# Attention and two MoE layers in one kernel: the x split ahead of the g split, the last y block copied later, the last output block in two halves

## The diff under test

Three places are edited. In tiles 1 to 7, VectorE splits x (at f = 5, 9, 13, 15) before it splits the previous g block, where it did so after the split of g and of the weight combination. At the joint of the two stages, the fourth y block of the last tile is copied by VectorE after the fourth quad of the second stage and no longer after the first, and its store, with the wait for all y stores, stands behind the loads of the second streamed quad. At the end, the last output block is no longer computed together with the third one, but after it, in two halves of 256 columns, each with its own PSUM bank, copy and store.

```diff
-            def store_y(t):
-                for d in range(KT):
+            def store_y(t, blocks_of_y):
+                for d in blocks_of_y:
...
-            store_y(NT - 1)
+            store_y(NT - 1, range(KT - 1))
             for i in range(N1, N1 + RAW):
                 load_weights(i)
-            for i in range(3):
-                sp.wait_ge(y_stored[i], 16 * Y_SLOT.count(i) * NT)
...
                     if t == 0 and c == 1:
+                        store_y(NT - 1, [KT - 1])
+                        for i in range(3):
+                            sp.wait_ge(y_stored[i], 16 * Y_SLOT.count(i) * NT)
                         for i in range(N1 + RAW, len(blocks)):
                             load_weights(i)
-                for b in range(TB):
+                for b in range(TB if t < NT - 1 else TB - 1):
                     sp.wait_ge(out_copied, TB * t + b + 1)
                     sp.dma_start(out[t, b], stage[:, b % 2]).then_inc(out_stored[b % 2], 16)
-            for i in range(2):
-                sp.wait_ge(out_stored[i], 16 * NT * TB // 2)
+            for half in range(2):
+                cols = slice(HALF * half, HALF * half + HALF)
+                sp.wait_ge(out_copied, NT * TB + half)
+                sp.dma_start(out[NT - 1, TB - 1, :, cols], stage[:, 1, cols]).then_inc(out_stored[1], 16)
+            sp.wait_ge(out_stored[0], 16 * 2 * NT)
+            sp.wait_ge(out_stored[1], 16 * (2 * NT + 1))
...
-                for pair in ((0, 1), (2, 3)):
+                for pair in ((0, 1), (2, 3)) if t < NT - 1 else ((0, 1), (2,)):
...
             for t in range(NT):
                 max_tile(t)
+            for half, ps in enumerate((out_ps[3], out_ps[0])):
+                cols = slice(HALF * half, HALF * half + HALF)
+                pe.wait_ge(*((c12_done, QUADS * NT - 1), (out_copied, TB * (NT - 1) + 1))[half])
+                for m in range(MB):
+                    tok = slice(P * (TB - 1), TOK)
+                    mm = product(ps[:, 0:HALF], m_hi[:, m, tok], m_lo[:, m, tok],
+                                 w2_hi[:, m, cols], w2_lo[:, m, cols], m == 0, m == MB - 1)
+                mm.then_inc(out_ready, 1)
...
-                for b in range(TB):
+                for b in range(TB if t < NT - 1 else TB - 1):
                     copy_out(t, b)
+            act.wait_ge(out_stored[1], 16 * (2 * NT - 1))
+            for half, ps in enumerate((out_ps[3], out_ps[0])):
+                act.wait_ge(out_ready, NT * TB + half)
+                nc.scalar.copy(stage[:, 1, HALF * half:HALF * half + HALF], ps[:, 0:HALF]).then_inc(out_copied, 1)
...
+                    if not first and not last and f in SPLIT_AT:
+                        split_x(t + 1, SPLIT_AT[f], 1 - slot, att_ps)
                     if f == 0 and not first:
                         split_g(t - 1, FB - 1)
...
-                    if not last and f in SPLIT_AT:
+                    if first and f in SPLIT_AT:
                         split_x(t + 1, SPLIT_AT[f], 1 - slot, att_ps)
...
-                    if t == 0 and q_ == 0:
+                    if t == 0 and q_ == 3:
                         copy_y(NT - 1, 3)
```

More of the change, by code:

```diff
@@ L329, in tile @@
                     if f == 1:
-                        store_y(t - 1)
+                        store_y(t - 1, range(KT))
                     if not last and f in BURST_AT:
```

## The computation

```python
# attention in chunks of 64 tokens, 8 batches x 8 heads x 576 tokens x 64
scores = scale * np.matmul(q_c, k_c.transpose(0, 1, 2, 4, 3))
scores = scores - np.max(scores, axis=-1, keepdims=True)
attn = np.exp(scores)
attn = attn / (np.sum(attn, axis=-1, keepdims=True) + 1e-09)
x = np.matmul(attn, v_c)          # then reshaped to 4608 tokens x 512
...
h = x @ w_in                      # 512 x 2048
g = np.maximum(h, 0.0) + np.log1p(np.exp(-np.abs(h)))
y = g @ w_out                     # 2048 x 512
...
h = np.maximum(np.maximum(y @ w1, y @ w2), y @ w3)   # 512 x 768 each
out = h @ w_out2                  # 768 x 512
```

## Where the time went without the edit

| quantity | value |
|---|---|
| median of 3 runs | 1408.98 us (1405.33 to 1409.13) |
| profiled execution, own time | 1405.13 us |
| profiled execution, span | 1403.4 us |
| PE busy | 1380.1 us (98%) |
| DVE busy | 957.9 us (68%) |
| ACT busy | 736.4 us (52%) |
| chain that ended last | PE 83%, DVE 10%, ACT 3%, issue 2%, DMA 1% |
| mean granted TensorE clock | 0.998 of full speed |

### Its profile

One profiled execution on the slowest core, in us unless ns is written; L12 is line 12 of the kernel. 1 busy time (PEld: TensorE's weight loads), 2 busy tenths in 40 slices (PEclk: granted clock), 3 DMA queues, 4 the chain that ended last, 5 costly groups with the idle time before them and its releaser, 6 DMA issues.

```text
span 1403.4 us, 25589 instructions
## 1 busy us (share of the span) xinstructions
PE 1380.1 (98%) x9842; PEld 1202.2 (86%) x9842; DVE 957.9 (68%) x1727; ACT 736.4 (52%) x1410; POOL 83.8 (6%) x82
## 2 busy tenths in 40 slices
PE   6999999999999999999999999999999999999999
PEld 4888888888888888888888888999999999999998
DVE  6877888888888888788887666646446464554633
ACT  5666565656565666566665665433344443444432
POOL 6750000000000000000000000300000000000000
PEclk9999999999999999999999999999999999999999
DMA  7422112112131221211211437835546354454532
GB/s 248 136 75 84 61 68 83 53 61 91 45 107 60 69 83 53 84 68 61 91 46 38 150 113 279 268 122 165 178 138 194 130 173 155 153 180 144 166 128 90
DMA packets 89689, 164.72 MB, mean 117 GB/s; under 512 B 9952, under 2 KB 9952, under 8 KB 89568
## 3 DMA queue, kind: packets, MB, share of 16 engines
q1 hardware_dynamic: 89568, 163.09, 34.8%
HBM read 127.66 MB, written 35.39 MB: 116 GB/s over the span
## 4 chain that ended last, share of the span: by engine, by line
PE 83%; DVE 10%; ACT 3%; issue 2%; DMA 1%; SPq 0%; DVEq 0%
PE pair L456 18%; PE pair L457 18%; PE pair L458 18%; PE pair L562 9%; PE pair L565 9%; PE pair L564 9%; DVE gsum L1052 2%; DVE expo L1047 2%; DVE gsum L1055 2%; DVE probs_t L942 1%; PE pair L507 1%; ACT g_hi L718 1%; PE pair L474 1%; DVE g_lo L954 1%; DMA y_scratch<-stage 1%
## 5 line engine op out<-in xcount | busy, mean ns | idle before, releaser
L562 PE MATMUL pair<-t_hi,res_win 128*128 128x256 f32 x882 | 243.8, 276 | 4.0 <-DVE best L1094 2.1
L565 PE MATMUL pair<-t_lo,res_win 128*128 128x256 f32 x882 | 243.6, 276 | 0.0
L564 PE MATMUL pair<-t_hi,res_win 128*128 128x256 f32 x882 | 243.5, 276 | 0.0
L456 PE MATMUL pair<-x_hi,win_hi 128*128 128x512 f32 x576 | 229.2, 398 | 0.0
L458 PE MATMUL pair<-x_lo,win_hi 128*128 128x512 f32 x576 | 225.0, 391 | 0.0
L457 PE MATMUL pair<-x_hi,win_lo 128*128 128x512 f32 x576 | 224.9, 390 | 0.0
L456 PE MATMUL pair<-g_hi,wout_hi 128*128 128x512 f32 x576 | 224.1, 389 | 0.0
L457 PE MATMUL pair<-g_hi,wout_lo 128*128 128x512 f32 x576 | 224.1, 389 | 0.0
L458 PE MATMUL pair<-g_lo,wout_hi 128*128 128x512 f32 x576 | 224.1, 389 | 0.0
L718 ACT CAST g_hi<-gsum 128x512 fp32r<-128x512 f32 x144 | 89.4, 621 | 229.1 <-DVE gsum L1055 229.0
L562 PEld LDWEIGHTS pair<-t_hi,res_win 128*128 128x128 f32 x882 | 165.6, 188 | 5.0 <-issue 2.3
(11 more groups left out here) (113 smaller groups left out, 2296.7 us busy)
## 6 DMA issues: line engine op xcount, KB each, us to landing
res_win<-w_scratch SPq DMA_DIRECT2D x273, 256.0 KB, 3.4
w_scratch<-combo SPq DMA_DIRECT2D x63, 256.0 KB, 2.0
y_scratch<-stage SPq DMA_DIRECT2D x36, 256.0 KB, 2.2
y_raw<-y_scratch SPq DMA_DIRECT2D x36, 256.0 KB, 4.1
out_dram<-stage SPq DMA_DIRECT2D x36, 256.0 KB, 2.0
q_sb<-q_dram SPq DMA_DIRECT2D x34, 256.0 KB, 2.9
k_sb<-k_dram SPq DMA_DIRECT2D x34, 256.0 KB, 3.1
v_sb<-v_dram SPq DMA_DIRECT2D x34, 256.0 KB, 3.5
```

The source lines that it names most:

```text
L456: pe.matmul(ps, w_hi, x_hi_, start=start, stop=False)
L562: pe.matmul(ps, hi, t_hi[:, i, kt], start=opens and kt == 0, stop=False, skip_group_check=True)
L564: pe.matmul(ps, lo, t_hi[:, i, kt], start=False, stop=False, skip_group_check=True)
L565: mm = pe.matmul(ps, hi, t_lo[:, i, kt], start=False, stop=kt == 1, skip_group_check=True)
```

## Measured

About level: a run takes 0.43% less time than it did.

| | before | after |
|---|---|---|
| median | 1409.06 us (10 runs) | 1402.38 us (10 runs) |
| range | 1404.64 to 1411.84 | 1399.21 to 1404.88 |
| profiled execution, own time | 1405.13 us | 1402.66 us |
| profiled execution, span | 1403.4 us | 1400.9 us |
| chain that ended last | PE 83%, DVE 10%, ACT 3% | PE 95%, DVE 2%, ACT 1% |

The ratio is 0.9957 with a 95% interval of 0.9941 to 0.9972, which is 6.1 us of 1409.06; the two medians lie 6.7 us apart. That the kernel is faster is clear. By the ratio it is faster by 0.43%, but the interval ends at 0.28%, just short of the bound of 0.3%.

A forecast was written before the change was run, and what follows sets the result against it. TensorE, busy 1380.1 of 1403.4 us, sets the time; only its idle moments can be won. Savings of 2.1, 3.1 and 0.3 us sum to 5.5: 1399.6 against the profile, 1403.5 against the median; predicted 1403.0 us, range 1399.0 to 1406.5.

The forecast's parts named there:

- the bound of 0.3%: Whole kernel: the prediction's line between faster and within; faster by over 0.3% was given 0.60, within 0.36, slower 0.04.
- Step one: Tiles 1 to 7: x split first fits VectorE's idle time, ending TensorE's 0.3 us wait per tile; 2.1 us less.
- Step two: Joint: VectorE's 7.07 us stand before the last y copy goes, and TensorE's waits shrink; 3.1 us less together.
- the wait of 2.1 us for a maximum: Joint: TensorE waits for a maximum that VectorE computes late, behind the last y copy; all 2.1 us were to go.
- the term for streamed weights: Joint: loads asked for 2 to 3 us sooner, but wanted 2.1 us sooner; 1 us counted of TensorE's 2.0 us wait.
- Step three: End: a 256-column copy and half-size store follow the last matmul, while 18 matmuls become 36 narrower; 0.3 us less.
- The way to a slower time: Joint: full DMA queue delivers streamed weights later, TensorE waits some 5 us more than it saves, 1410 us; slower: 0.04.

## Afterwards

### Why the prediction was right on the time and wrong on one place

**Main cause, shown.** The kernel got faster (ratio 0.9957, 0.9941 to 0.9972, 6.7 us by the medians) because TensorE, which is busy 98% of the span, lost idle time in two places. With the joint's edit alone (the last y block copied by VectorE behind the fourth quad, and stored behind the second streamed quad's loads) the ratio was 0.9967 (0.9957 to 0.9978), 4.7 us of 1409.35, or 3.4 us by the medians, with the stretch at the joint 57.2 us against 60.2 to 61.6 in the five profiles with the old order there. With the order of the splits alone it was 0.9988 (0.9976 to 0.9999), 1.7 us, and 2.6 us less in the trace. With the end alone it was 1.0002 (0.9990 to 1.0015). The product of the three ratios is 0.9957. By the medians the three gains are 5.3 us of the 6.7. So within their intervals the parts simply add up; that the product agrees to the last digit is chance.

**Step one, x split ahead of g: right in kind, the place wrong, the size a little low.** The prediction said that the last attend of each tile waits 0.3 us for the split of x, and that the split fits into the 0.69 us in which VectorE waits for ScalarE's rounding. The second half is what the trace after shows: x_lo runs at 709.64 us, right behind the g sum, and g_lo at 710.40. But the waiting attend is the second of four, at f = 6, not the last. The change moved all four splits, so that the wrong place cost the forecast nothing: that was luck. Moving the split at f = 13 alone left seven waits of 2.1 us in all (727.3 us for tiles 1 to 8, 727.2 before); moving the one at f = 5 alone gave 724.8, nearly the 724.6 of all four. The reading had taken its VectorE rows from f = 13 of tile 7 and the waits from a total, and had not matched the two: the attend behind those rows starts 0.57 us after its split, the one at f = 6 only 0.14 us. The term was put at 2.1 us and measured 2.6 in the traces (1.7 us in timed runs, whose interval of 0.1 to 3.4 takes in both). The waits of these seven tiles were 2.0 us as the trace counts them, which is from the modelled end of the matmul before. From start to start, the last matmul and the attend stood 0.67 us apart before (709.45 to 710.12) and 0.32 after (711.17 to 711.49); in each of the seven tiles the difference is 0.35 to 0.37 us, 2.5 us in all.

**Step two, the joint: right in kind, a little undersized, with the queue's part too small.** The prediction counted the wait of 2.1 us for a maximum in full. Of the 2.0 us for streamed weights it counted 1 us, because it had their loads asked for 2 to 3 us sooner and wanted 2.1 us sooner: 3.1 us together. The waits fell from 4.1 to 0.4 us, so the term for streamed weights was 1.6 us and not 1. Measured from the first split of t of the last tile, the loads were issued 20.8 us behind it before (877.30 less 856.49) and 14.1 us after (871.91 less 857.83): 6.7 us sooner, not 2 to 3, because the queue no longer stood at the fourth y store. The joint took 3.3 us less between the two profiles (60.2 to 56.9); with the joint's edit alone the kernel took 3.4 us less by the medians and 4.7 by the ratio (by its interval 3.1 to 6.1).

The prediction had no term for the clock, and a loss by it at the joint came and went. Of the five profiles with the old order there, three showed a granted clock of 0.90 to 0.93 over 20 us (joint 60.4, 61.3 and 61.6 us), and two, that of the kernel before among them, 1.00 (60.2 and 61.0 us). With the splits alone, for example, the joint had one wait of 2.8 us, 1.3 us less waiting than before, and still took 60.4 us. Behind that wait its windows were (busy us of PE, PEld, DVE, ACT and POOL with the number of instructions, then clock, DMA share and GB/s):

```profile
878.00:880.00 2.00, 2.00 (x10) 2.00 (x11) 1.72 (x4) 0.89 (x2) 0.53 (x1) 0.57 1.00 326
880.00:882.00 2.00, 2.00 (x13) 2.00 (x12) 0.42 (x1) 0.05 (x1) 1.92 (x3) 0.57 0.95 335
```

TensorE ran 23 matmuls in these 4 us, where at a clock of 1.00 it ran 20 in 2 us: about 1.7 us lost, an estimate from these counts. Both kernels with the joint's whole edit stayed at 1.00. Over all profiles, the five with the old order took 60.9 us at the joint on average and the two with the new one 57.05, some 3.9 us less. That the clock makes up the part of the timed gain beyond the waits fits these figures, but it is not shown: no experiment held the clock fixed.

**Both edits at the joint are needed.** With the copy alone moved, TensorE waited 12.8 us for streamed weights, since the loads stood in the queue behind a store that waited for the copy, and the kernel took 1418.9 us in its one run against a median of 1409.35. With the store alone moved, the wait for weights went, but VectorE still stood 7.28 us and TensorE 2.3 us (joint 59.0 us, ratio 0.9976, 0.9961 to 0.9992).

**Step three, the end: right.** 0.3 us was estimated; the last stretch took 486.2 us with the end's edit (and 486.2 with the whole change) against 486.5 to 486.7 without. That is below what timed runs can resolve: with the end alone the ratio was 1.0002 (0.9990 to 1.0015). The stores of 256 KB landed after 2.0 us and those of 128 KB after 1.7, so half the bytes saved 0.3 us. For transfers issued by GpSimd, the Trainium skill's page "DMA: Bandwidth & Descriptors" puts most of a transfer's fixed cost in the receipt of the write ("Anatomy of one DMA — SWDGE (gpsimd) path"). The times of the sync engine's stores here, which fell by much less than half, are in keeping with a large fixed cost, but do not show what it consists of.

**The way to a slower time did not come.** It was that raw weights, y and slot loads, asked for at once, deliver the streamed weights too late. The queue did run full after the change (386 to 407 GB/s from 866 to 880 us), yet TensorE's wait for streamed weights fell from 2.0 to 0.4 us.

**The sum.** 5.5 us were forecast; measured were 6.7 by the medians, 6.1 by the ratio (3.9 to 8.3 by its interval) and 6.4 in the changed stretches of the two profiles. 1403.0 us were named and 1402.38 measured: that it came so near is in part luck, since the interval is far wider and all three terms were a little low in the profiles (2.1 against 2.6 us, 3.1 against 3.3, 0.3 against 0.5). The profiled execution of before was a quick one: its first stretch (tile 0 and the loads ahead of it) took 129.3 us, against 130.2 to 133.5 in the others with the same code. So the two profiles differ by 2.5 us only, and 1399.6 us, which the prediction named against that profile, was not met by the profiled execution of after (1402.66).

### What to carry to other kernels

When the limiting engine is 98% busy, look up each of its idle moments by its time in the trace and follow that one back; a total and a row of the same pair of lines from another iteration can belong to different instances. Moving work into an engine's gap pays only where someone waits for that work: of four moved splits, one brought 2.4 of the 2.6 us. When a copy is put off, put off what waits for it in an ordered queue as well, or everything behind it is put off too: the copy moved alone cost 9.6 us in one run, and together with its store it gained 3.4 us by the medians and 4.7 by the ratio.

### What was not expected of the hardware

The granted clock moved on waits as short as those at the joint, and not each time. With the splits alone it was 0.57 from 878 to 882 us, a mixture of the two levels, behind a wait of 2.8 us. With the end alone it was 0.63 and 0.52 in the windows from 888 to 892 us, behind waits of 1.6, 1.9 and 0.5 us in the 10 us before. It stayed at 1.00 behind one of 2.3 us with the store alone, and behind waits of 2.1, 1.0 and 0.9 us in the kernel before. After the wait of 12.8 us, with the copy alone moved, it was 0.50 (1.2 GHz) from 894 to 898 us, with TensorE busy all of the time. The Trainium skill states (page "TensorE: Matmul & The Clock Gate", section "Part 1: The HAM clock gate") that the throttled state is the default, which activity releases; the 0.50 behind the long wait agrees with it.

The first stretch, with the same code in nine kernels, took 129.3 to 133.5 us in single executions, a spread of 4.2 us, about as large as the larger of the two gains.
